# Loads of r and v moved behind the DRAM trips of results, and four kinds of attention visits moved half a slot to a slot forward

**Profile.** One profiled execution on the slowest core, in us unless ns is written; L12 is line 12 of the kernel. 1 busy time (PEld: TensorE's weight loads), 2 busy tenths in 40 slices (PEclk: granted clock), 3 DMA queues, 4 the chain that ended last, 5 costly groups with the idle time before them and its releaser, 6 DMA issues.

```text
span 963.5 us, 23711 instructions
## 1 busy us (share of the span) xinstructions
PE 935.1 (97%) x10660; PEld 781.6 (81%) x10660; DVE 580.9 (60%) x887; ACT 314.7 (33%) x612; POOL 49.5 (5%) x38
## 2 busy tenths in 40 slices
PE   7989999998999899989999999999999999999998
PEld 5889888886888688878888888888888888888887
DVE  6778858845864686477546794544545445445443
ACT  4664552433254324333333321222122212212211
POOL 0000000000000000000005760000000000000000
PEclk6899999999999999999999999999999999999999
DMA  6871170054006301620025240010010010000000
GB/s 186 241 220 40 27 203 35 3 159 134 35 22 190 116 2 58 184 86 3 3 67 197 95 135 0 1 67 1 1 66 0 23 44 1 33 1 0 33 1 33
DMA packets 28885, 66.06 MB, mean 69 GB/s; under 512 B 3088, under 2 KB 12816, under 8 KB 28784
## 3 DMA queue, kind: packets, MB, share of 16 engines
q1 hardware_dynamic: 28784, 64.54, 21.7%
HBM read 51.95 MB, written 12.58 MB: 67 GB/s over the span
## 4 chain that ended last, share of the span: by engine, by line
PE 80%; DMA 4%; DVE 2%; ACT 1%; SPq 1%; issue 1%; DVEq 0%; ACTq 0%
PE banks L1115 36%; PE banks L1131 35%; PE banks L988 5%; DMA y_mid_dram<-Yf 2%; PE banks L1038 2%; DMA x<-y_mid_dram 1%; PE banks L1001 1%; DMA A<-in_r_dram 1%; PE banks L1015 1%; SPq L330 1%; DVE S L773 0%; DVE S L775 0%; PE banks L1149 0%; SPq L287 0%; ACT pos L600 0%
## 5 line engine op out<-in xcount | busy, mean ns | idle before, releaser
L1131 PE MATMUL banks<-gh,wsp 128*128 128x512 f32 (+1 forms) x1236 | 393.2, 376 | 0.2 <-DVE gl L857 0.2
L1131 PEld LDWEIGHTS banks<-gh,wsp 128*128 128x128 f32 x1236 | 228.0, 188 | 42.2 <-DVE gl L857 0.4
L1131 PE MATMUL banks<-gl,wsp 128*128 128x512 f32 (+1 forms) x618 | 230.4, 373 | 0.0
L862 DVE SCALAR_TENSOR_TENSOR pos<-pos,banks 128x512 f32<-128x512 f32 x96 | 66.0, 687 | 175.0 <-ACT pos L609 175.0
L1115 PE MATMUL banks<-xh_even,wsp 128*128 128x512 f32 (+1 forms) x672 | 154.6, 366 | 7.8 <-ACT xh_even L555 7.4
L609 ACT ACTIVATE pos<-banks,three 128x512 f32<-128x512 f32 x96 | 66.3, 690 | 286.8 <-PE banks L1115 286.8
L1115 PE MATMUL banks<-xh_odd,wsp 128*128 128x512 f32 x576 | 148.5, 393 | 3.3 <-ACT xh_odd L555 3.3
L846 DVE SCALAR_TENSOR_TENSOR pos<-neg,minus_slopes,pos 128x512 f32<-128x512 f32 (+1 forms) x112 | 78.5, 701 | 111.0 <-ACT pos L600 110.5
L1115 PEld LDWEIGHTS banks<-xh_even,wsp 128*128 128x128 f32 x672 | 114.2, 189 | 29.0 <-ACT xh_even L555 8.2
L1131 PEld LDWEIGHTS banks<-gl,wsp 128*128 128x128 f32 x618 | 116.4, 188 | 19.8
L1115 PEld LDWEIGHTS banks<-xh_odd,wsp 128*128 128x128 f32 x576 | 106.8, 188 | 26.0 <-ACT xh_odd L555 3.7
(11 more groups left out here) (88 smaller groups left out, 646.2 us busy)
## 6 DMA issues: line engine op xcount, KB each, us to landing
stage<-in_w_dram SPq DMA_DIRECT2D x32, 384.0 KB, 3.1
K<-in_k_dram SPq DMA_DIRECT2D x12, 448.0 KB, 3.7
W<-in_w_dram SPq DMA_DIRECT2D x12, 448.0 KB, 5.1
R<-in_r_dram SPq DMA_DIRECT2D x12, 448.0 KB, 7.1
KU<-in_k_dram SPq DMA_DIRECT2D x11, 448.0 KB, 4.3
A<-in_r_dram SPq DMA_DIRECT2D x11, 448.0 KB, 6.5
V<-in_v_dram SPq DMA_DIRECT2D x12, 384.0 KB, 5.2
xin<-x_dram SPq DMA_DIRECT2D x6, 768.0 KB, 5.0
```

The costliest lines, as they stand in the source:

```text
L862: nc.vector.scalar_tensor_tensor(out=pos[:, j], in0=pos[:, j], scalar=6.0, in1=psum[i % HR], op0=ALU.min, op1=ALU.mult).then_inc(g_ready, 1)
L1131: last = nc.tensor.matmul(psum[YBANK + window][:, 0:n], w_[a][:, window * 128:(window + 1) * 128], g_[b], start=(f == 0 and j == 0), stop= ...
```

**Starting point.**

- time, median of 3 (range): 968.49 us (965.93 to 968.54)
- the profiled execution's own time, its span: 965.42 us, 963.5 us
- TensorE busy: 935.1 us (97%)
- VectorE, ScalarE busy: 580.9 us (60%), 314.7 us (33%)
- DMA: 66.06 MB, 69 GB/s on average
- mean granted TensorE clock: 0.986

**Reference program.**

```python
for t in range(S):
    cur = einsum('bhd,bhe->bhde', u * k[t], v[t])
    y[t] = einsum('bhd,bhde->bhe', r[t], state + cur)
    state = w[t][..., None] * state + einsum('bhd,bhe->bhde', k[t], v[t])
x = y.transpose(0, 2, 1, 3).reshape(B * S, H * D)
h = x @ moe_w_in;   x = (maximum(h, 0) + alpha * minimum(h, 0)) @ moe_w_out
h = x @ moe2_w_in;  out = (h * clip(h + 3, 0, 6) / 6) @ moe2_w_out
```

**Modification.** Three things change. The place numbers of kk go from slots 14 and 15 to 13 and 14, of kv from 16 and 18 to 15 and 17, of y of group 1 from 21 to 20 (y of group 0 stays at 19), and of t of group 0 from 24 to 23. `move_y` is cut in two: it now ends behind the four writes, and `read_x` does the waits and the read. In units 2 to 5 SyncE's order was, for each group, load of r for the u product (`load_ru`), write and read of the result, load of v, load of r; it becomes as shown below. Unit 5 has no loads of a next step in either kernel.

```diff
-    AT_STEP = (-5, -4, 0, 5, 7, 10, 12, 14, 15, 16, 18, 19, 24, 21, 25)
+    AT_STEP = (-5, -4, 0, 5, 7, 10, 12, 13, 14, 15, 17, 19, 23, 20, 25)
...
                         for half in range(2):
                             sp.dma_start(by_feature[a, a ^ half], Yf[HB * half:HB * half + D, a].rearrange("p q m i -> p q (m i)")
                                          ).then_inc(y_written, 16)
+
+                def read_x(c, g):
                     sp.wait_ge(y_written, 64 * (moved_at(c, g) + 1))
                     if c > 2:
                         sp.wait_ge(xl_ready, x_split(c - 1, g))
...
-                    for g in BOTH:
+                    if N in MOVED:
                         if c < NC:
+                            load_ru(c, 0)
+                        move_y(N, 0)
+                        read_x(N, 0)
+                        move_y(N, 1)
+                        if c < NC:
+                            load_ru(c, 1)
+                        read_x(N, 1)
+                        if c < NC:
+                            for g in BOTH:
+                                load_r(c, g)
+                                load_v(c, g)
+                    else:
+                        for g in BOTH:
                             load_ru(c, g)
-                        if N in MOVED:
-                            move_y(N, g)
-                        if c < NC:
                             load_v(c, g)
                             load_r(c, g)
                     store(N, x1[N - 1])
```

**After the run.** Faster: a run takes 1.6% less time than it did.

The changed kernel took 950.56 us (median of 4, 950.06 to 952.58); the kernel before, now with 4 runs, 967.21 us (962.91 to 968.54). The ratio is 0.9839, 95% interval 0.9803 to 0.9875: faster, by 12 to 19 us.

The account below looks back on a forecast made before the run. TensorE, 97% busy, was taken to bound the kernel, so only its waits could be won: 10.7 us of waits + 2.5 of slow matmuls - 0.5 for visits = 12.7 us less, giving 955.8 us, between 952.0 and 960.5.

Parts of the forecast that it names:

- Waits removed: Ends of units 2, 3 and 4: TensorE's three waits for the next input's second half, 10.7 us in all, should vanish.
- Why the write was slow: Second result's write to DRAM: about 4 us of each slow write put down to loads of r and v ahead.
- What the trip gained: Trip through DRAM: about 4 us from moved loads, one 2.04 us piece from the earlier result, some lost; about 5 together.
- the loss that was counted: Second copy into Yf must wait until the first write has landed, losing some of the trip's gain; no separate size.
- the slow matmuls behind a wait: Matmuls just behind the three waits: 3.16 us for a piece that takes 2.04; about 2.5 us more gain in all.
- The charge of 0.5 us for crowded visits: Other visits keep at least one piece between them, enough for their banks to empty; 0.5 us charged against the gain.
- The starting point: Base of the forecast: 12.7 us subtracted from 968.49 us, the median of three runs of the kernel before.
- one way to a slower kernel: TensorE waits for banks in all four steps, ScalarE releases hidden tiles late, three waits unchanged: 972 us; slower 0.03.

**Why the prediction was right in kind and too small in size.**

**The main cause.** TensorE bounds the kernel, and at the ends of units 2, 3 and 4 it stood idle for 3.2 to 4.1 us, 10.7 us in all, until the second half of the next input had been through DRAM and back (a write, a read, and a split into high and low parts). The last write of that trip was issued on SyncE's one DMA queue behind 1280 KB of loads for the next step. From the end of the second result to the input being ready that trip took 14.5, 13.7 and 13.6 us before, against 10.4 us of other TensorE work. The change shortens the trip to 11.5, 10.5 and 10.5 us and lengthens the work beside it to 12.5 us. The waits are gone, and so are the clock drops that came behind two of them. With the order of SyncE's issues alone the kernel took 0.9892 of the time before (955.66 us against 966.42), with the visits' slots alone 0.9976 (interval up to 1.0001), with both 0.9839.

**Waits removed: right.** The prediction counted on all three vanishing, 10.7 us; the profile after has none.

**Why the write was slow: right and shown, a little too large.** The prediction put about 4 us of each second write down to the loads of r and v ahead of it. With the whole new order of issues but the old slots, issue of the write to issue of the read fell from 8.7, 7.9 and 8.9 us to 5.0, 4.0 and 4.4: 3.7 to 4.5 us. With only r and v moved, and the load of 448 KB for the u product still ahead of the write, it was 6.0, 5.2 and 4.7 us: r and v cost 2.7, 2.7 and 4.2 us, and the third load, which the prediction does not name, up to 1.1. All these transfers go through one DMA queue: a transfer that something waits for stands behind what was put there before it. The Trainium skill, "DMA: Bandwidth & Descriptors", section "Queues, rings and completion order", says that each DMA engine consumes a ring's descriptors in order; the traces agree.

**What the trip gained: the total right, its parts not.** The sum gave the trip 4 us from the order and about 2 from the earlier result, less a loss because the second copy into Yf must wait for the first write, about 5 in all. That loss was 1.0, 0.2 and 0 us. The loss that came was another, on the read, which the prediction left at nothing: with the order alone it met the load for the u product and gave 1.3 to 2.8 us back, and 3.3 us of waits were left. In the changed kernel the read took 4.2, 4.7 and 3.7 us to the split, against 3.2 to 3.4 before. The trip itself got 3 us shorter, and the earlier result gives TensorE one more piece of 2.04 us in the meantime. Together that is about 5 us of room a trip. The order alone would not have removed the waits. That the total came out as forecast is partly luck: the loss that was counted and the one that came were each about 1 us.

**The two parts need each other.** With the old order the earlier result gained almost nothing (9.9 us of waits left), because its write could not be issued ahead of the loads and the trip grew to 15.4 to 16.2 us. With the new order the same slots are worth about 5 us (955.66 against 950.56, from separate sets of runs, and 5.0 us between the two profiled spans). The times alone do not prove this, since the intervals of the two ratios, 0.9859 to 0.9924 and 0.9803 to 0.9875, overlap; the trips and waits show it.

**The step that failed: the slow matmuls behind a wait, put at 2.5 us, measured 3.9 us.** The prediction read one slow hidden tile, 3.16 us for a piece of 2.04. Three times that is 3.4 us, and it put 2.5; it left out the attention visit behind the tile, which was slow too (1.37 us in step 2, where it takes 1.09). From the first hidden tile to the next result piece it took 4.95, 4.95 and 3.43 us before and 3.13 us after. The granted clock over those stretches alone was 0.66 and 0.65 in the first two, part of each at the lower level of 1.2 GHz, and 1.00 in the third; after the change it is 1.00 in all three. The cause was tested: in the kernel before with throwaway matmuls in the waits, the trips about as late, the clock stayed at 1.00 and the kernel took 0.9961 (0.9932 to 0.9991) of the time before. The Trainium skill, "TensorE: Matmul & The Clock Gate", section "What's actually happening", says that "the default state is throttled, and activity releases the throttle"; by that rule filling the gaps keeps the clock up, and the trace agrees. Up to 0.3 us a wait is not the clock: the filled kernel still took 3.46, 3.43 and 3.29 us where the changed one took 3.13. This term is 1.4 us of the 5.2 by which the forecast of 955.8 missed 950.56; two more parts are the charge for the visits and the start, below.

**How large that term is differs from run to run.** The profile of before that the prediction rested on had two clock drops. With the slots alone there were three, at clocks of 0.66 to 0.69 and with 5.3 us lost behind 9.9 us of waits.

**The charge of 0.5 us for crowded visits was wrong in sign.** No visit waited for its banks. Three waits of 0.2 us for the state ahead of the first result went away instead, and all in all the visits took 0.4 us less: 0.9 us of the miss.

**The starting point is the largest part of the miss, about 3 us.** The forecast subtracted 12.7 us from the median of three runs, 968.49 us. The same kernel's profiled execution took 965.42 us, and its later runs had medians of 966.42 us (23 runs) and 970.08 us (7 runs), from 962.88 to 973.15 us. Against 15.0 us in the profiles, the error of the sum is 2.3 us; the rest of the 5.2 us lies in where the subtraction began. In the 23 runs lower granted clocks went with longer times: the seven at a mean clock of 0.989 took 962.88 to 964.80 us, the four at 0.984 took 969.30 to 972.46. So the spread of the kernel before fits a number of clock drops that differs from run to run; there is a trace of only one execution of that kernel, so this is not shown.

**The other side.** The forecast named one way to a slower kernel: ScalarE, held by the copy that must wait for the first write, would release hidden tiles late. ScalarE did wait for that write (2.6 us idle before the copy in step 3), but the copy began only 0.2 us after the result was done and no tile waited for it.

**What to carry to other kernels.**

When a transfer is on the critical path, list what the same queue was given before it and between its two halves: here 832 KB of loads with no hurry (r and v of the next step) cost it 2.6 to 3.6 us a trip (the trips with those loads alone moved took 11.9, 10.6 and 10.0 us), and giving the transfer its data earlier was worth little until they were gone. Count a TensorE wait at more than its length: 3 to 4 us of idle cost 0.3 to 1.9 us more in the matmuls behind it, and filling an idle stretch with throwaway matmuls is a quick test of that. Take the base of a forecast from many runs, or forecast the difference of two profiles, when the kernel before has waits that make its time spread.

**What the runs showed of the hardware.**

- A wait of 3.25 us left the granted clock at 1.00 in one place, and one of 2.94 us (step 4 with the slots alone) was followed by a stretch at 0.67 in another. The length of the wait alone does not decide; behind waits of 0.2 to 1.5 us the granted clock was 1.00 each time in these profiles.
- Without loads in the queue a write of 384 KB and its read back took 7.5 us in all (issue of the write to ready input, step 5 of the kernel before). The same pair took 12.1 us in step 3, behind 1280 KB of loads and with 832 KB more behind the read.
- In step 5 of the changed kernel, with no loads at all, the second write took 5.4 us to the read, against 3.5 us before. It was issued 1 us after the first read instead of 3 us. The other profiles agree: 5.6 and 4.6 us where the write came within 1 us of the read, 3.5 and 3.6 us where it came 3 us behind. That the two shared the DMA engines is likely but was not tried by itself.
